# Mixture-of-experts layer: the first expert's first two blocks woven into the end of the MLP, and earlier k and q loads in attention

## The edit

In attention, the stacking of a pair is cut into its two heads, and the loads of k and q of the pair after it (k ahead of q, where q was ahead of k) are issued between the two heads' stacking copies, no longer behind both.

The MLP and the experts become one program block. At the beginning of the last MLP tile VectorE looks which expert has most tokens in the lists of the first 16 tiles (`first_expert`), and that expert is run first, with its labels swapped in for expert 0; its first two blocks are taken as full, from tokens of those 16 tiles. Their gathers need neither the tables nor the last tiles' lists. Their products (`first_product(0)`, `first_product(1)`, `second_product(0)`, `second_product(1)`) are issued on TensorE in pieces between the last tile's `turn_y`, `logits`, `ranks` and `list_tokens` and the picking of ids. All splits of that expert's weights are spread in the same way over the tail of the MLP on ScalarE (high) and VectorE (low). The tables (`slot_tables`) are computed on VectorE in between, now with a permutation of the experts, and weights are loaded by labels read from a register. The rest of the experts runs as before, from slot 2 on, with tiles placed over buffers of the earlier stages.

```diff
@@ -217,18 +217,17 @@
                 stack_rows(1, kH_st, kH, kH)
                 stack_rows(1, kL_st, kL, kL)
 
-            def stack_qk(n):
+            def stack_qk(n, a):
                 sp.wait_ge(qk_split, n + 1)
                 if n >= 2:
                     sp.wait_ge(sc_done, 2 * NT * (n - 1))
-                for a in range(2):
-                    head = slice(a * D, (a + 1) * D)
-                    for dst, first, second in ((q_st, qH, qL), (kH_st, kH, kH), (kL_st, kL, kL)):
-                        to = dst[n % 2][a]
-                        sp.dma_start(to[0:D, 0:S].bitcast(F32), first[head, :].bitcast(F32)
-                                     ).then_inc(qk_stacked[a], 16)
-                        sp.dma_start(to[D:P, 0:S].bitcast(F32), second[head, :].bitcast(F32)
-                                     ).then_inc(qk_stacked[a], 16)
+                head = slice(a * D, (a + 1) * D)
+                for dst, first, second in ((q_st, qH, qL), (kH_st, kH, kH), (kL_st, kL, kL)):
+                    to = dst[n % 2][a]
+                    sp.dma_start(to[0:D, 0:S].bitcast(F32), first[head, :].bitcast(F32)
+                                 ).then_inc(qk_stacked[a], 16)
+                    sp.dma_start(to[D:P, 0:S].bitcast(F32), second[head, :].bitcast(F32)
+                                 ).then_inc(qk_stacked[a], 16)
 
             def stack_phi(n):
                 sp.wait_ge(phi_split, n + 1)
@@ -260,10 +259,12 @@
                 if n + 1 == 0:
                     stack_first()
                 elif n + 1 < PAIRS:
-                    stack_qk(n + 1)
+                    stack_qk(n + 1, 0)
                 if 2 <= n + 2 < PAIRS:
+                    load_k(n + 2)
                     load_q(n + 2)
-                    load_k(n + 2)
+                if 1 <= n + 1 < PAIRS:
+                    stack_qk(n + 1, 1)
                 if n + 1 < PAIRS:
                     stack_phi(n + 1)
                 if n + 2 < PAIRS:
@@ -696,7 +697,7 @@
                     normalise()
 
 
-def gated_mlp_program(nc, sh, x_dram, w_out, w_router, w1, w2, y_dram):
...
+        def weight_piece(part, par, i):
+            begin = par * APART + part + i * 1024
+            return w_all[:, begin:begin + 1024]
+
+        room = {}
...
         pv = [sh["scores"][:, (2 + i) * FC:(3 + i) * FC] for i in range(2)]
         turn = [pb(f"turn{i}", [P, FC]) for i in range(2)]
         py = pb("py", [P, DM])
         pr = pb("pr", [P, FC])
+        ph = pg
+        pth = pv
+        ptx = turn[1]
+
+        def x_bank(j):
+            return ptx[:, :] if j else pth[0]
 
         consts = sem("b_consts")
         gp = sem("b_pool")
...
+            def load_expert(p):
+                label = sp.value_load(lab_i[0:1, p:p + 1], min_val=0, max_val=NE - 1)
+                for i, (piece, source) in enumerate(expert_pieces(sh, w1, w2, label)):
+                    if p >= 1:
+                        sp.wait_ge(w_ready, PIECES * (p - 1) + i + 1)
+                    sp.dma_start(piece, source).then_inc(raw_loaded[i], 16)
+
+            sp.wait_ge(labels_known, 1)
             sp.wait_ge(gv_done, NC * T)
-            for i, (piece, source) in enumerate(expert_pieces(sh, w1, w2, 0)):
-                sp.dma_start(piece, source).then_inc(sh["raw_loaded"][i], 16)
+            load_expert(0)
             store_y(T - 2, 0)
-            for par in range(2):
-                sp.wait_ge(y_stored[par], 16 * HALF)
-            sp.wait_ge(filled, 16)
+            for p in range(1, NE):
+                load_expert(p)
 
...
+            def gather(j):
+                ids = ids_all if j >= 2 else sh["ids_first"]
+                if j >= 2:
+                    pool.wait_ge(x_turned, j - 1)
+                    pool.wait_ge(exp_done, 2 * (j - 1))
+                rows = y_dram[:, :] if j >= 2 else y_dram[0:EARLY_TILES * P, :]
+                pool.indirect_dma_start(xg[j % 2][:, :], None, rows, bass.IndirectOffsetOnAxis(ids[:, j:j + 1], 0)
+                                        ).then_inc(gathered[j % 2], 16)
...
+            gather(1)
+            token_weight(0)
+            token_weight(1)
+            pool.wait_ge(all_ready, 1)
             for par in range(2):
                 pool.wait_ge(y_stored[par], 16 * HALF)
             pool.wait_ge(filled, 16)
-            pool.indirect_dma_start(sh["x_first"][:, :], None, y_dram[:, :],
-                                    bass.IndirectOffsetOnAxis(sh["ids_first"][:, 0:1], 0)
-                                    ).then_inc(sh["gathered"][0], 16)
...
                 if not is_tile(t, T - 1):
                     products(t + 1, 0, 1 - par)
+                else:
+                    turn_x(0)
                 out_product(t, 2)
-                if prev:
+                if prev and not is_tile(t, T - 1):
                     list_tokens(t - 1)
 
+            def turn_x(j):
+                pe.wait_ge(gathered[j % 2], 16 * (j // 2 + 1))
+                if j >= 1:
+                    pe.wait_ge(x_high, j)
+                if 1 <= j <= DVE_SLOTS + 1:
+                    pe.wait_ge(x_ready, j)
+                if j == 0:
+                    pe.wait_ge(hid_ready, NC * T)
+                if j == 1:
+                    pe.wait_ge(turn_free, turn_no(T - 1, HID2) + 1)
+                for k in range(KD):
+                    mm = pe.transpose(x_bank(j)[:, k * P:(k + 1) * P], xg[j % 2][:, k * P:(k + 1) * P], ident[:, :])
+                mm.then_inc(x_turned, 1)
+
+            def turn_h(j, c):
...
+            def first_product(j, e, par, some=None):
+                pe.wait_ge(x_ready, j + 1)
+                if j >= 1:
+                    pe.wait_ge(h_ready, HC * j)
+                for k in some or range(KD):
+                    pe.wait_ge(w_ready, e * PIECES + (k + 1))
+                    begin, end = k == 0, k == KD - 1
+                    for c in range(HC):
+                        pe.matmul(ph[c][:, :], cxH[:, k, :], weight(H_AT, par, k, c), start=begin, stop=False)
+                        pe.matmul(ph[c][:, :], cxH[:, k, :], weight(L_AT, par, k, c), start=False, stop=False)
+                        mm = pe.matmul(ph[c][:, :], cxL[:, k, :], weight(H_AT, par, k, c), start=False, stop=end)
+                if end:
+                    mm.then_inc(first_done, 1)
...
             both(pe, body)
+            first_product(0, 0, 0, range(1))
+            list_tokens(T - 2)
+            first_product(0, 0, 0, range(1, 2))
             turn_y(T - 1, 1)
+            first_product(0, 0, 0, range(2, 3))
             logits(T - 1)
+            first_product(0, 0, 0, range(3, KD))
+            turn_x(1)
             ranks(T - 1)
+            for c in range(HC):
+                turn_h(0, c)
+            first_product(1, 0, 0, range(2))
             list_tokens(T - 1)
+            first_product(1, 0, 0, range(2, KD))
+            turn_lists()
+            second_product(0, 0, 0, range(KD, KD + 2))
+            pick_ids()
+            second_product(0, 0, 0, range(KD + 2, PIECES))
+            for c in range(HC):
+                turn_h(1, c)
+            second_product(1, 0, 0, range(KD, KD + 2))
+            pe.wait_ge(tables, 2)
+            turn_x(2)
+            second_product(1, 0, 0, range(KD + 2, PIECES))
+            earlier = slot_expert(2)
+            first_product(2, *earlier)
+            turn_x(3)
+            for j in range(3, SLOTS):
+                current = slot_expert(j)
+                for c in range(HC):
+                    turn_h(j - 1, c)
+                first_product(j, *current)
+                if j + 1 < SLOTS:
+                    turn_x(j + 1)
+                second_product(j - 1, *earlier)
...
             def expert_high(i):
-                act.wait_ge(sh["raw_loaded"][i], 16)
-                act.activation(sh["wH"][:, 0, i, :], sh["w_raw"][:, i, :], ACT.Copy).then_inc(sh["w_high_act"], 1)
+                act.wait_ge(raw_loaded[i], 16)
+                act.activation(weight_piece(H_AT, 0, i), w_raw[:, i, :], ACT.Copy).then_inc(w_high_act, 1)
+
+            def high_x(j):
+                act.wait_ge(x_turned, j + 1)
+                if j >= 1:
+                    act.wait_ge(x_ready, j)
+                    act.wait_ge(first_done, j)
+                if j > DVE_SLOTS:
+                    act.activation(xT[:, :, :], x_bank(j), ACT.Copy)
+                act.activation(cxH[:, :, :], x_bank(j), ACT.Copy).then_inc(x_high, 1)
...
+                if last:
+                    expert_high(0)
                 high(t, par, HID2, sH[:, 2 * KF:3 * KF, :])
                 if not last:
                     sigmoid(t + 1, 0, 1 - par)
                 else:
-                    for i in range(2):
-                        expert_high(i)
+                    high_x(0)
+                    expert_high(1)
+                    expert_high(2)
                 copy_y(t, par, it)
 
             out_high(0)
             sigmoid(0, 0, 0)
             both(act, body)
```

(227 more changed lines are left out.)

590 lines of the change are left out of this document (219 added, 371 removed).

## The program it belongs to

```python
def _attn_ref(q, k, v, M_prev, z_prev, beta):       # B, H, S, D = 4, 8, 576, 64
    scores = q @ k^T / sqrt(D), causal; a = softmax(scores); local = a @ v
    q_p = phi(q)                                     # phi(x) = where(x > 0, x + 1, exp(x))
    mem_out = (q_p @ M_prev) / (q_p . z_prev + 1e-6)
    g = sigmoid(beta)
    return g * mem_out + (1 - g) * local             # -> x, 2304 tokens x 512

def _moe_ref(x, w_gate, w_val, w_out, rms_g):        # a gated MLP, d_ff = 1536
    xn = x / sqrt(mean(x * x) + 1e-6) * rms_g
    g = xn @ w_gate
    return (g * sigmoid(g) * (xn @ w_val)) @ w_out   # -> 2304 x 512

def _moe2_ref(x, w_gate, w_output_gate, w1, w2):     # top-1 of E = 8 experts, F = 1024
    logits = x @ w_gate
    e_idx = argmax(logits, axis=1)
    gate_w = softmax(logits)[token, e_idx]
    eom = sigmoid(x @ w_output_gate)
    for e in range(8):
        mask = e_idx == e
        h = maximum(x[mask] @ w1[e], 0.0)
        out[mask] = gate_w[mask] * eom[mask, e] * (h @ w2[e])
```

## The kernel as it stood

| what | value |
| --- | --- |
| time, median of 3 runs | 1145.64 us (1142.37 to 1158.02) |
| the profiled execution: own time, span | 1147.2 us, 1145.5 us |
| TensorE (PE) busy over the span | 1080.2 us, 94% |
| VectorE, ScalarE, GpSimd busy | 613.5, 441.2, 447.9 us |
| PE busy in 800 to 825 us, per 5 us | 3.81, 1.26, 0.42, 1.65, 4.18 us |
| VectorE (DVE) busy there, per 5 us | 3.84, 4.22, 1.13, 4.19, 5.00 us |
| granted TensorE clock there, share of full | 1.00, 0.63, 0.50, 0.50, 0.50 |
| PE busy in 50 to 200 us and 200 to 400 us (attention) | 139.56 and 192.47 us |
| VectorE busy in the same two stretches | 135.50 and 132.21 us |
| DMA engines' busy share in the same two | 0.90 and 0.44 |

### Its profile

One profiled execution on the slowest core, in us unless ns is written; L12 is line 12 of the kernel. 1 busy time (PEld: TensorE's weight loads), 2 busy tenths in 40 slices (PEclk: granted clock), 3 DMA queues, 4 the chain that ended last, 5 costly groups with the idle time before them and its releaser, 6 DMA issues. The chain is left out here.

```text
span 1145.5 us, 19294 instructions
## 1 busy us (share of the span) xinstructions
PE 1080.2 (94%) x6170; PEld 901.9 (79%) x6170; DVE 613.5 (54%) x1355; ACT 441.2 (39%) x917; POOL 447.9 (39%) x496
## 2 busy tenths in 40 slices
PE   3899999999999999999999999999589999999996
PEld 3778887888788888888888888887378888888885
DVE  4789999999544444444444444443652329570510
ACT  4677787687422111111111111112324344344332
POOL 4588887786300000000000000000336778886761
PEclk9999999999999999999999999999699999999999
DMA  8888999986310000000000000003552436572100
GB/s 183 218 226 242 242 247 277 244 229 168 96 56 19 20 19 19 19 26 22 21 24 19 19 19 19 9 9 130 171 198 81 152 112 199 186 229 65 56 27 1
DMA packets 66059, 123.55 MB, mean 108 GB/s; under 512 B 9326, under 2 KB 20606, under 8 KB 65986
## 3 DMA queue, kind: packets, MB, share of 16 engines
q1 hardware_dynamic: 61362, 109.96, 33.1%
q0 software_dynamic: 4032, 11.50, 3.3%
q10 hardware_dynamic: 592, 1.16, 0.4%
HBM read 70.52 MB, written 16.14 MB: 76 GB/s over the span
## 5 line engine op out<-in xcount | busy, mean ns | idle before, releaser
L893 POOL TENSOR_SCALAR mean<-ssum 128x1 f32<-128x1 f32 x17 | 3.2, 191 | 432.4 <-ACT sq L1030 432.4
L1112 DVE TENSOR_TENSOR gs<-scores,sig 128x512 f32<-128x512 f32 x54 | 37.3, 691 | 200.9 <-ACT sig L1036 200.9
L441 PE MATMUL heads_out<-v_hl,pTH 128*128 128x208 f32 (+1 forms) x480 | 111.5, 280 | 18.1 <-DVE pTL L637 15.5
L1036 ACT ACTIVATE sig<-scores 128x512 f32<-128x512 f32 x54 | 32.3, 598 | 243.1 <-PE scores L68 243.1
L1611 DVE CAST wH<-w_raw 128x1024 fp32r<-128x1024 f32 x56 | 49.2, 880 | 128.4 <-PE ph L1464 84.9
L441 PEld LDWEIGHTS heads_out<-v_hl,pTH 128*128 128x128 f32 (+1 forms) x480 | 81.6, 173 | 29.2 <-DVE pTL L637 27.9
L442 PE MATMUL heads_out<-v_hl,pTL 128*128 128x208 f32 (+1 forms) x480 | 101.4, 258 | 0.0
L1621 DVE TENSOR_TENSOR wL<-w_raw,wH 128x1024 fp32r<-128x1024 f32 x62 | 90.3, 1463 | 0.0
L637 DVE TENSOR_TENSOR pTL<-turned,pTH 128x128 fp32r<-128x128 f32 (+4 forms) x160 | 76.4, 478 | 25.5 <-ACT pTH L523 25.2
L65 PE MATMUL scores<-gvH,xH 128*128 128x512 f32 x216 | 88.9, 412 | 0.3 <-PEq L87 0.3
L959 PE MATMUL py<-woH,sH 128*128 128x512 f32 x216 | 87.1, 403 | 1.6 <-DVE sL L1123 1.6
(11 more groups left out here) (224 smaller groups left out, 2890.9 us busy)
## 6 DMA issues: line engine op xcount, KB each, us to landing
w_raw<-w SPq DMA_DIRECT2D x64, 512.0 KB, 4.3
kH_st<-kH SPq DMA_DIRECT2D x64, 144.0 KB, 2.8
kL_st<-kL SPq DMA_DIRECT2D x62, 144.0 KB, 2.9
gv_raw<-gv_chunks SPq DMA_DIRECT2D x12, 512.0 KB, 5.4
v_raw<-v_pairs SPq DMA_DIRECT2D x16, 320.0 KB, 3.6
q_st<-qH SPq DMA_DIRECT2D x32, 144.0 KB, 2.9
q_st<-qL SPq DMA_DIRECT2D x32, 144.0 KB, 2.9
phi_st<-phiH SPq DMA_DIRECT2D x32, 144.0 KB, 3.6
```

The lines of the kernel that those rows point to most:

```text
L441: pe.matmul(to, pTH[g % 2][:, part], values, start=False, stop=False, skip_group_check=True)
```

## Expected

The prediction took TensorE, busy for 94% of the span, to bound the kernel. From 1145.6 us it took 13 us for the woven stage and 4 us for earlier loads: 1128.6, say 1128 us, range 1117 to 1139.

## On the chip

Change in run time: -0.67%.

The kernel after takes 1139.86 us (median of 20 runs, 1135.61 to 1146.21) against 1146.84 us before (20 runs): a ratio of 0.9933, 95% interval 0.9912 to 0.9954. It is faster by 7 us, where 17.6 us had been forecast, and its time lies above the whole predicted range of 1117 to 1139 us.

The account below looks back on a forecast made before the run.

Parts of the forecast that it names:

- The hole between MLP and experts: TensorE's 33.2 us from the MLP's end to the second block: about 23 us waits and half clock, net gain 13 us.
- those 10 us: New holes on TensorE in the woven stage: 9 us from VectorE's tables and splits, 1 us for the third block's gather.
- The earlier loads gain 4 us in attention: Attention: ScalarE waits 24.6 us for k, TensorE 15.5 us behind VectorE; earlier loads counted as 4 us gained.
- The strongest way to the other side: Attention: busy DMA engines bring second head's stacks 1.5 us late for each of 14 pairs, weaving gains nothing: about 1160 us.

## Looking back

### Why the prediction was wrong

The main cause first. The weave of the first expert into the MLP's end gains 12 to 14 us, and the earlier loads of k and q give 5 to 7 of them back, because they let GpSimd run ahead into the moments in which VectorE, the engine that bounds attention, needs to read two SBUF tensors at once. GpSimd's wait for q's high part fell from 48.9 to 22.1 us, and VectorE's busy time from 50 to 290 us rose from 217.8 to 233.2 us. With the attention part undone the kernel takes 1132.92 us, with both parts 1139.86 us, and with the attention part alone 1151.97 us against 1146.8 us before. With 0.6 us of useless work on GpSimd in each pair, which delays it, and the new loads kept, it takes 1130.35 us.

**The hole between MLP and experts can be filled with woven work, for 13 us: right in place and net size.** The prediction reckoned 23 us of waits and half clock between the MLP's end and the second block, less 10 us for what would open anew, so 13 us. The kernel with the weave alone is 12.8 us shorter than before from the MLP's start on, the kernel after 12.2 us. The new holes on TensorE's timeline add up to 8.9 us, and a stretch at half the granted clock behind two of them, 832 to 835 us, costs 1.6 us more.

**Where those 10 us come from: half right, and the sum owes something to luck.** VectorE's chain of routing, tables and splits was to cost 9 us and the gather of the third block 1 us. VectorE was reckoned busy for about 30 us up to 830 us with low splits of 1.46 us; it was busy for 22.1 us from 800 to 830 us, and the eight low splits took 1.22 us each. TensorE's four holes behind it add up to 4.8 us (0.56 + 1.58 + 1.41 + 1.21), among them 1.58 us until the lists are turned and 1.41 us until the seventh piece of weights is split, which stands behind the tables. The gather made no hole. The rest was not in the prediction: 1.0 us behind ScalarE, the 1.6 us of half clock, and the largest hole, 3.17 us ahead of the fourth block, for a subtraction on GpSimd that took 2.52 us instead of 1.30 while VectorE was splitting weights.

**The earlier loads gain 4 us in attention: this step failed.** The prediction read ScalarE's 24.6 us of waiting for k as time that TensorE would partly get back, and counted 4 us for it without a working. The wait vanished, and the MLP started 5.2 us later in the trace; alone, in the kernel before, the earlier loads made the time 5.2 us longer (1151.97 against 1146.76 us). VectorE was busy for 217.8 us of the 240 between 50 and 290 us, and TensorE's 15.5 us of waits for it stood in the same list; with 91% busy in a stage of short dependent steps it was the engine to look at. An earlier k could only help through VectorE, and it made VectorE slower: 233.2 us of the same 240. Its additions of 128x10 numbers (the denominators) went from a mean of 660 to 996 ns, its products of the same size (the coefficients) from 686 to 1050 ns, and its sum for phi from 794 to 1168 ns, all operations with two SBUF inputs. Its maxima and its reductions, which read PSUM, kept their durations (the 512 wide maximum took 676 and 677 ns). In a steady pair of before, the product for the coefficients starts at 143.33 us, in the last 0.4 us of GpSimd's low split of q, and takes 0.40 us, ahead of the low split of k (143.66 us). In one of after the split of k starts first, at 159.37 us, the product at 159.67 us, and it takes 1.16 us, until that split is over. All 107 of these additions and products that took over 0.3 us in the two traces, from 20 to 310 us, ended within 0.04 us of an instruction of GpSimd.

This goes beyond reading the durations together, since the kernel with the zero fill changed only GpSimd's work ahead of its splits, and so their start, and the second denominator of a pair fell from 1.29 to 0.49 us, the sum for phi from 1.18 to 0.74 to 0.81 us. Leaving out GpSimd's low split of v instead brought that denominator from 1.29 to 0.15 us and the time to 1134.3 us. The Trainium skill states the mechanism, in "SBUF — State Buffer", section "Who interferes with whom": a VectorE instruction with two SBUF inputs contends with a GpSimd instruction that reads SBUF, and a second instruction that comes to the shared ports blocks until the first is through, rather than sharing. The trace agrees: the product of the coefficients ends at 160.83 us and the split at 160.80. In the experts it is GpSimd's subtraction that stretches, from 1.30 to 2.52 us, beside VectorE's weight splits. Who comes second is less plain there: GpSimd's row starts at 851.24 us, 0.17 us ahead of VectorE's low split, but inside the cast before it (850.80 to 851.49 us).

**The strongest way to the other side: the right place with the wrong mechanism.** The prediction's case for a slower kernel had attention lose because the second head's stacks would come late on busy DMA engines, 1.5 us for each pair, and the weave gain nothing, 1160 us. Attention did lose, 5.2 us or some 0.35 us a pair, but TensorE waits in no group of the list for a stacking copy, VectorE's operations are what became longer, and the weave gained its 12 us.

**What stays open.** The kernel with the zero fill is 2.6 us faster than the one with the attention part undone (1130.35 and 1132.92 us), and its MLP starts 2.6 us earlier. That may be what an early k is really worth once GpSimd is out of the way, but the intervals of their ratios to the kernel before, 0.9806 to 0.9925 and 0.9852 to 0.9922, overlap, so it is not shown. Nor is it shown what tips a run from one pace into the other: with k ahead of q behind the stacks, one trace changes from pairs mostly 16.4 to 16.8 us apart to pairs of 17.2 to 18.4 us, behind one pair of 19.7 us with a granted clock of 0.83 from 190 to 200 us. Such a delay alone is not enough: the trace with the zero fill has a pair of 20.7 us and the same 0.83 in the same stretch, and goes on at 16.4 to 16.9 us.

### What to carry to other kernels

Before a wait is taken from an engine off the critical path, see which engine starts earlier for it, and what it will then run beside: here the wait of ScalarE for k had kept GpSimd's SBUF reads off most of VectorE's two-input operations. A tiny operation whose mean is several times its shortest duration (0.16 and 1.05 us for ten numbers a partition) is a sign of such a meeting, and its end beside the other engine's timeline tells in two lines; the proof is a run that moves only the other engine. When two edits come together, read the time at a border between their stages first: one start, 296.0 against 301.2 us, showed that a change faster by 7 us was one of 12 us with a loss inside.

### What the runs showed of the hardware

- A VectorE addition or product of 128x10 float32 numbers with both inputs in SBUF takes 0.16 us alone. Issued while GpSimd is in an instruction on SBUF tensors, it lasts until that one ends: 0.40 us where 0.4 us of GpSimd's 1.42 us subtraction were left, 1.16 us where the next subtraction (1.43 us) had started 0.30 us before it. The same held for all 107 that took over 0.3 us in the traces of before and after.
- GpSimd can be the one that pays: its subtraction of 128x512 numbers takes 1.29 to 1.31 us with VectorE idle, and 2.52 us once beside a VectorE subtraction of 1.22 us.
- More work can make a kernel faster: 0.58 us of zero fill in each pair on an engine that is busy for some 79% of the stage took 9.5 us off the kernel after, 1139.86 to 1130.35 us (7.8 us by the ratios to the kernel before).
- Attention can lock into a period. After the change the pairs were 17.93 to 17.97 us apart, eleven times in a row, with `coef`, `den` and `phi_e` at the same durations in each; with GpSimd later they ran at 16.1 to 17.6 us, but for one of 20.7 us, and varied.
